# Two chained MLPs on one core: the order of VectorE's two chains, a power-of-two factor, a moved table load, earlier down groups, and a middle tail in PSUM

## The chip, the cores and the metric

The kernel runs on one core of a Trainium2 chip. The time is device microseconds of one execution, the median over several runs. The engines are named as in the profile: PE (TensorE matmuls), PEld (its weight loads), DVE (VectorE), ACT (ScalarE), POOL (GpSimd), SP (SyncE, which issues the loads and stores).

## The reference, cut to what matters

```python
x = taps_mix(x, weight_gen)            # 8192 tokens, 192 wide; softmax over 7 taps
h = x @ w_in1;  g = h - tanh(h);  x = g @ w_out1          # MLP 1, 192 -> 2048 -> 192
h = x @ w_in2                                             # MLP 2, the same sizes
P = a[0] + a[1]*h + a[2]*h*h + a[3]*h*h*h
Q = 1.0 + abs(b[0])*abs(h) + abs(b[1])*h*h
out = (P / (Q + 1e-6)) @ w_out2
```

## The kernel before

The 8192 tokens are cut into 16 blocks of 512. The 2048 hidden columns are cut into 16 chunks of 128, and the 16 chunks into two halves of 8. MLP 2 runs one block behind MLP 1: in step n of the outer loop (18 steps, `body(n)` on each engine), MLP 1 works on block n and MLP 2 on block n-1. The semaphores and the order of the Python code fix everything by hand; each engine executes its list in order.

A half of a step has two phases.

**Phase A** is MLP 1 up: PE computes eight hidden chunks (five matmuls each, lines 387 to 391; called A0 to A7 here), ACT takes tanh (L309), DVE subtracts (L547), ACT casts the high part (`g1_hi`, L315) and POOL makes the low part (`g1_lo`, L258). A2 and A3 write into the two PSUM banks in which MLP 2 of the half before kept its reciprocals, so they wait until its last two chunks are finished. In the first half of a step, MLP 1's result of the block before is split in phase A into the input of MLP 2 (L319 to L323 on ACT, L552 to L559 on DVE); L555 adds the two parts of the tail and L559 subtracts its rounded part. The second half splits the next block's input instead (L286, L287, L469, L471).

**Phase B** is MLP 2, chunk by chunk (c = 0 to 7), with MLP 1 down (L395 to L399) between. For one chunk:

- PE: up(c), lines 387 to 391 with the second weights. It waits for numerator(c-2), since there are two banks.
- ACT: Identity(c) L344 (a[2] and a[3] go in as negatives), Square(c) L347, Abs(c) L348; with Abs done, POOL adds the last two (L265).
- ACT: Ln(c) L357 of the denominator, then Exp(c) L369, which gives 1/Q in PSUM. Both sit one chunk later in ACT's list, behind Abs(c+1). Exp(c) waits for corrected(c-2).
- DVE: product(c) L579 waits for Abs(c), numerator(c) L581 follows it. Then one Newton step two chunks later in DVE's list: quotient(c) L527 waits for Exp(c), scaled(c) L530, corrected(c) L534. So DVE's list in chunk c reads quotient, scaled, corrected of c-2, then product, numerator of c.
- PE: down2(c) L407, four fp32 weight loads and matmuls, waits for corrected(c). Three chunks later in PE's list: behind up(c+3) and the down group of c+3, ahead of up(c+4). The last three chunks' down2 stand in the next phase A, behind A1, A2 and A3.

The Newton steps of chunks 6 and 7 stand in the next phase A, ahead of L547 of its chunk 0 and of its chunk 1. Ln and Exp belong to one activation table set and tanh to another, so ACT loads a table at the start of phase A (ahead of the first tanh) and again in phase B (L353, ahead of the first Ln). LN_SCALE and LN_SHIFT scale the argument of Ln by 2 to the -64 and shift it back in Exp by a bias that Exp reads from a [128,1] tile.

## Time and profile before

| what | value |
|---|---|
| median of 3 runs | 1456.74 us (1456.34 to 1456.78) |
| the profiled execution | 1456.5 us, of which its span 1454.7 us |
| PE busy | 1295.5 us, 89% of the span |
| ACT busy | 1256.0 us, 86% |
| DVE busy | 1163.6 us, 80% |
| POOL busy | 982.7 us, 68% |
| mean granted TensorE clock | 0.992 |

A busy PE is not a PE at its peak, since matmuls overlap in its pipeline. In the timelines the first column is an instruction's start in us from the span's start, the second its duration; in square brackets stand the engine's idle time ahead of it and what ended that. The busy shares are means over two phases with different limits, so they don't say which wait ends last; the timelines of a half do. Steps 1 to 15 have both MLPs (thirty halves), step 0 has MLP 1 alone and step 16 MLP 2 alone.

### The profile page before, as it was taken

What the parts mean: (1) busy time and instruction counts of PE and PEld (TensorE: products, weight loads), DVE (VectorE), ACT (ScalarE), POOL (GpSimd) and SP (SyncE); (2) the same over time, 40 slices, a digit from 0 to 9 for tenths busy, and PEclk for the clock granted to TensorE, in tenths of its full rate; (3) what the DMA queues carried; (4) which work ended last, traced back from release to release, by engine and by line L of the source; (5) the groups of instructions that cost most, each with busy time, mean ns of one, the idle gap of its engine ahead of it and who ended that gap; (6) DMA issues with size and microseconds to landing.
All of it is one profiled execution on the core that took longest, in us unless ns stands there. A gap on an engine that the chain in (4) does not pass through costs nothing.

```text
span 1454.7 us, 20302 instructions
## 1 busy us (share of the span) xinstructions
PE 1295.5 (89%) x6016; PEld 1065.2 (73%) x6016; DVE 1163.6 (80%) x1752; ACT 1256.0 (86%) x1974; POOL 982.7 (68%) x716
## 2 busy tenths in 40 slices
PE   1789999999999999999999999999999999999876
PEld 1568777777877777777777877777787777777754
DVE  7757888778888777888777788777788877788877
ACT  3568999989899898989989899998989989898877
POOL 5487686767768676676867768776776867654422
PEclk9899999999999999999999999999999999999999
DMA  7300010000000000000000001000000000000000
GB/s 190 103 1 31 1 34 9 11 30 11 30 0 11 30 11 30 11 30 0 11 30 11 30 0 41 0 11 30 11 30 0 11 30 11 1 12 1 1 11 12
DMA packets 12256, 31.57 MB, mean 22 GB/s; under 512 B 1220, under 2 KB 7490, under 8 KB 11712
## 3 DMA queue, kind: packets, MB, share of 16 engines
q1 hardware_dynamic: 11936, 31.19, 6.9%
q8 instruction: 15, 0.25, 0.1%
q14 instruction: 17, 0.14, 0.0%
q10 hardware_dynamic: 288, 0.00, 0.0%
HBM read 24.89 MB, written 6.29 MB: 21 GB/s over the span
## 4 chain that ended last, share of the span: by engine, by line
DVE 45%; PE 23%; issue 16%; ACT 11%; POOL 2%; DMA 1%; DVEq 0%; ACTq 0%; SPq 0%; POOLq 0%
DVE work L579 10%; DVE work L581 9%; DVE hid L530 9%; DVE work L527 8%; PE acc L407 7%; PE hid L387 3%; DVE work L534 3%; PE hid L388 3%; PE hid L391 3%; PE hid L389 3%; PE hid L390 3%; DVE in_tail L559 2%; DVE g L547 2%; ACT L353 2%; POOL g_lo L258 2%
## 5 line engine op out<-in xcount | busy, mean ns | idle before, releaser
L265 POOL TENSOR_TENSOR work<-work 128x512 f32<-128x512 f32 x256 | 331.3, 1294 | 232.3 <-ACT work L348 228.3
L258 POOL TENSOR_TENSOR g_lo<-g,g_hi 128x512 fp32r<-128x512 f32 x256 | 335.5, 1322 | 217.7 <-ACT g_hi L315 217.2
L407 PE MATMUL acc<-down,work 128*128 128x192 f32 x2048 | 380.6, 329 | 40.9 <-DVE work L534 40.9
L407 PEld LDWEIGHTS acc<-down,work 128*128 128x128 f32 x2048 | 343.9, 190 | 78.3 <-DVE work L534 43.4
L387 PE MATMUL hid<-in_hi,up_hi 128*128 128x512 f32 x512 | 247.8, 484 | 90.0 <-DVE work L581 54.4
L547 DVE TENSOR_TENSOR g<-hid,g 128x512 f32<-128x512 f32 x256 | 170.5, 685 | 108.1 <-ACT g L309 107.7
L579 DVE TENSOR_TENSOR work<-work,hid 128x512 f32<-128x512 f32 x256 | 174.5, 682 | 100.5 <-ACT work L348 100.1
L309 ACT ACTIVATE g<-hid 128x512 f32<-128x512 f32 x256 | 150.1, 598 | 84.8 <-PE hid L391 53.1
L344 ACT ACTIVATE work<-hid,neg 128x512 f32<-128x512 f32 x256 | 196.6, 768 | 13.9 <-PE hid L391 12.0
L389 PE MATMUL hid<-in_hi,up_lo 128*128 128x512 f32 x512 | 204.7, 400 | 0.0
L388 PE MATMUL hid<-in_lo,up_hi 128*128 128x512 f32 x512 | 204.5, 399 | 0.0
L390 PE MATMUL hid<-in_tail,up_tail_hi 128*128 128x512 f32 x512 | 203.9, 398 | 0.0
L391 PE MATMUL hid<-in_tail,up_tail_lo 128*128 128x512 f32 x512 | 203.6, 398 | 0.0
L315 ACT CAST g_hi<-g 128x512 fp32r<-128x512 f32 x256 | 157.0, 616 | 53.1 <-DVE g L547 53.1
L387 PEld LDWEIGHTS hid<-in_hi,up_hi 128*128 128x128 f32 x512 | 97.4, 190 | 142.2 <-DVE work L581 88.4
L534 DVE SCALAR_TENSOR_TENSOR work<-work,hid 128x512 f32<-128x512 f32 x256 | 176.3, 688 | 28.3
L581 DVE SCALAR_TENSOR_TENSOR work<-work,neg,hid 128x512 f32<-128x512 f32 x256 | 191.4, 748 | 9.1
L527 DVE SCALAR_TENSOR_TENSOR work<-work,hid 128x512 f32<-128x512 f32 x256 | 174.3, 681 | 24.5 <-ACT hid L369 24.5
L530 DVE SCALAR_TENSOR_TENSOR hid<-work,neg,hid 128x512 f32<-128x512 f32 x256 | 191.7, 749 | 0.0
L357 ACT ACTIVATE work<-work,biases 128x512 f32<-128x512 f32 x256 | 185.4, 724 | 2.7
L369 ACT ACTIVATE hid<-work,biases 128x512 f32<-128x512 f32 x256 | 177.3, 692 | 8.3
L348 ACT ACTIVATE work<-hid,absb 128x512 f32<-128x512 f32 x256 | 175.6, 686 | 0.0
(76 smaller groups left out, 1990.5 us busy)
## 6 DMA issues: line engine op xcount, KB each, us to landing
x_rows<-in_x SPq DMA_DIRECT2D x14, 960.0 KB
out<-res SPq DMA_DIRECT2D x16, 384.0 KB, 2.3
work<-in_moe_w_in SPq DMA_DIRECT2D x2, 1024.0 KB, 11.9
work<-in_moe_w_in SPq DMA_DIRECT2D x4, 512.0 KB, 13.0
taps<-in_weight_gen SPq DMA_DIRECT2D x16, 112.0 KB, 2.0
work<-in_moe_w_out SPq DMA_DIRECT2D x1, 1536.0 KB, 19.6
down<-in_moe_w_out SPq DMA_DIRECT2D x1, 1536.0 KB, 9.4
x_rows<-in_x SPq DMA_DIRECT2D x1, 768.0 KB
```

The lines of the kernel that those rows point to most:

```text
L258: nc.gpsimd.tensor_tensor(g1_lo[:, cc, :], g1[:, cc % G_SLOTS, :], g1_hi[:, cc, :].bitcast(F32), ALU.subtract).then_inc(lo1_ready, 1)
L265: nc.gpsimd.tensor_tensor(quad[:, jj % W_SLOTS, :], quad[:, jj % W_SLOTS, :], lin[:, jj % A_SLOTS, :], ALU.add).then_inc(q_ready, 1)
L387: nc.tensor.matmul(h, up_hi[i][:, f], in_hi[i][:, :], start=True, stop=False)
L388: nc.tensor.matmul(h, up_hi[i][:, f], in_lo[i][:, :], start=False, stop=False)
L389: nc.tensor.matmul(h, up_lo[i][:, f], in_hi[i][:, :], start=False, stop=False)
L390: nc.tensor.matmul(h, up_tail_hi[i][:, f], in_tail[i][:, :], start=False, stop=False)
L391: nc.tensor.matmul(h, up_tail_lo[i][:, f], in_tail[i][:, :], start=False, stop=True).then_inc(done, 1)
L407: mm = nc.tensor.matmul(acc2[:, t // 2, t % 2 * D:(t % 2 + 1) * D], acts[:, t * P:(t + 1) * P], down2[:, c, :], start=(c == 0 and t % 2 == ...
L527: nc.vector.scalar_tensor_tensor(out=q, in0=q, scalar=Q0, in1=r, op0=ALU.add, op1=ALU.mult).then_inc(newton_done, 1)
L530: nc.vector.scalar_tensor_tensor(out=r, in0=s, scalar=neg[:, 0:1], in1=r, op0=ALU.add, op1=ALU.mult).then_inc(scaled_done, 1)
L579: nc.vector.tensor_tensor(s, s, h, ALU.mult).then_inc(s2_done, 1)
L581: nc.vector.scalar_tensor_tensor(out=s, in0=s, scalar=neg[:, 1:2], in1=h, op0=ALU.add, op1=ALU.mult).then_inc(num_ready, 1)
```

## The change

Five edits, none of which changes the number of matmuls or of elementwise steps on data:

1. On DVE, the Newton step (`newton`) is split into `quotient`, `scaled` and `corrected`, and from the third chunk of a half on they alternate with `product` and `numerator`. The two Newton steps at the start of phase A stay as they were.
2. The denominator and the numerator are scaled by 2 to the -40 through the coefficients (`neg`, `root`, `biases`), so that Exp has no bias tile and Ln no scale. In the same edit ACT's list in phase B changes: Ln(c-1) now stands between Square(c) and Abs(c), where it stood behind Abs(c).
3. The load of the table set of Ln and Exp moves from phase B into phase A, behind its last tanh and ahead of the last `g1_hi` cast. It is issued in steps 1 to 15 alone.
4. MLP 1 down: from c = 1 on each group stands one chunk earlier in PE's list (c = 1 issues two groups, c = 7 none).
5. The sum of the middle tail (L555) is written back into PSUM, from which L323 and L559 read it.

The core of the diff:

```diff
+                        if has1(n) and has2(n - 1) and cc == HALF:
+                            nc.scalar.preload_act_table_set("natural_log_exp_and_others")
...
                             nc.scalar.activation(quad[:, jj % W_SLOTS, :], h, ACT.Square, scale=root[:, 5:6])
-                            nc.scalar.activation(lin[:, jj % A_SLOTS, :], h, ACT.Abs,
-                                                 scale=absb[:, 0:1]).then_inc(hid2_read, 1)
...
-                        if has2(n - 1) and cc == 1:
-                            nc.scalar.preload_act_table_set("natural_log_exp_and_others")
                         if old:
...
                             nc.scalar.activation(lin[:, jo, :], quad[:, (jj - 1) % W_SLOTS, :], ACT.Ln,
-                                                 bias=biases[:, 0:1], scale=LN_SCALE).then_inc(ln_done, 1)
+                                                 bias=biases[:, 0:1]).then_inc(ln_done, 1)
+                        if new:
+                            nc.scalar.activation(lin[:, jj % A_SLOTS, :], h, ACT.Abs,
+                                                 scale=root[:, 6:7]).then_inc(hid2_read, 1)
...
                             nc.scalar.activation(hid[:, 2 + (cc - 1) % 2, :], lin[:, jo, :], ACT.Exp,
-                                                 bias=biases[:, 1:2], scale=-1.0).then_inc(rec_ready, 1)
+                                                 scale=-1.0).then_inc(rec_ready, 1)
...
-                                nc.scalar.copy(in_tail[1][0:D1, :], mid_tail[:, 1, :]).then_inc(mid_cast, 1)
+                                nc.scalar.copy(in_tail[1][0:D1, :], acc1[0:D1, 1, :]).then_inc(mid_cast, 1)
...
-                            pe.wait_ge(lo1_ready, n * NC + c + 1)
-                            down1_chunk(c, g1_hi[:, cc, :], g1_lo[:, cc, :])
+                            if cc < 2:
+                                mlp1_down(n, half, cc)
+                            if 1 <= cc < HALF - 1:
+                                mlp1_down(n, half, cc + 1)
...
                             if cc >= 2:
-                                newton(n - 1, c - 2)
+                                quotient(n - 1, c - 2)
...
                             nc.vector.tensor_tensor(s, s, h, ALU.mult).then_inc(s2_done, 1)
+                            if cc >= 2:
+                                scaled(n - 1, c - 2)
...
                                                            op0=ALU.add, op1=ALU.mult).then_inc(num_ready, 1)
+                            if cc >= 2:
+                                corrected(n - 1, c - 2)
```

On DVE, one chunk of phase B in the loop. Before, from quotient(c-2) to numerator(c):

```order
L527 SCALAR_TENSOR_TENSOR work<-work,hid 128x512 [waits rec_ready]
L530 SCALAR_TENSOR_TENSOR hid<-work,neg,hid 128x512 [waits num_ready]
L534 SCALAR_TENSOR_TENSOR work<-work,hid 128x512 [waits scaled_done,newton_done]
L578 REGISTER_ALU
L579 TENSOR_TENSOR work<-work,hid 128x512 [waits hid2_read]
L581 SCALAR_TENSOR_TENSOR work<-work,neg,hid 128x512 [waits s2_done]
```

And in the changed kernel, whose lines are quotient L534, product L595, scaled L541, numerator L599, corrected L547:

```order
L534 SCALAR_TENSOR_TENSOR work<-work,hid 128x512 [waits rec_ready]
L594 REGISTER_ALU
L595 TENSOR_TENSOR work<-work,hid 128x512 [waits hid2_read]
L541 SCALAR_TENSOR_TENSOR hid<-work,neg,hid 128x512 [waits num_ready]
L599 SCALAR_TENSOR_TENSOR work<-work,neg,hid 128x512 [waits s2_done]
L547 SCALAR_TENSOR_TENSOR work<-work,hid 128x512 [waits scaled_done,newton_done]
```

The corrected step of chunk c-2 now stands behind product(c), which waits for Abs(c), and behind numerator(c); the five steps and their waits are the same.

On ACT, the end of phase A and the first chunks of phase B in the first half of a step. Before, from the last tanh to the first Exp:

```order
L309 ACTIVATE g<-hid 128x512 [waits lo1_ready,hid1_ready]
L315 CAST g_hi<-g 128x512 [waits down1_done,g1_ready] x2
L344 ACTIVATE work<-hid,neg 128x512 [waits down2_done,hid2_ready]
L347 ACTIVATE work<-hid,root 128x512 [waits g2_ready]
L348 ACTIVATE work<-hid,absb 128x512
L344 ACTIVATE work<-hid,neg 128x512 [waits down2_done,hid2_ready]
L347 ACTIVATE work<-hid,root 128x512 [waits g2_ready]
L348 ACTIVATE work<-hid,absb 128x512
L353 ACT_TABLE_LOAD
L357 ACTIVATE work<-work,biases 128x512 [waits q_ready]
L369 ACTIVATE hid<-work,biases 128x512 [waits g1_ready,ln_done]
```

And in the changed kernel, where tanh is L308, the cast L316, Identity L347, Square L350, Ln L354, Abs L357 and Exp L372:

```order
L308 ACTIVATE g<-hid 128x512 [waits lo1_ready,hid1_ready]
L316 CAST g_hi<-g 128x512 [waits down1_done,g1_ready]
L311 ACT_TABLE_LOAD
L316 CAST g_hi<-g 128x512 [waits down1_done,g1_ready]
L347 ACTIVATE work<-hid,neg 128x512 [waits down2_done,hid2_ready]
L350 ACTIVATE work<-hid,root 128x512 [waits g2_ready]
L357 ACTIVATE work<-hid,root 128x512
L347 ACTIVATE work<-hid,neg 128x512 [waits down2_done,hid2_ready]
L350 ACTIVATE work<-hid,root 128x512 [waits g2_ready]
L354 ACTIVATE work<-work,biases 128x512 [waits q_ready]
L357 ACTIVATE work<-hid,root 128x512
L372 ACTIVATE hid<-work 128x512 [waits g1_ready,ln_done]
```

The load moved ahead of the last cast, and Ln of chunk 0, with its wait for POOL's add (q_ready), moved ahead of Abs of chunk 1.

## Rows read from the trace of the kernel before

**Rows 1.** Busy time of each engine in two stretches: length, PE, PEld, DVE, ACT, POOL, clock, DMA.
```profile
688.16:731.18 43.02, 39.50 (x184) 32.66 (x184) 34.62 (x52) 39.45 (x63) 34.15 (x25) 1.00 0.02 9
1382.38:1416.58 34.20, 24.03 (x104) 17.88 (x105) 26.63 (x40) 27.57 (x42) 10.22 (x8) 0.95 0.03 12
```
**Rows 2.** Timeline of PE: starts and waits in and around one half.
```profile
693.05 0.53 PE L387 MATMUL hid<-in_hi,up_hi 128*128 128x512 f32 x1
...
704.20 0.39 PE L387 MATMUL hid<-in_hi,up_hi 128*128 128x512 f32 x1
...
712.68 1.54 PE L407 MATMUL acc<-down,work 128*128 128x192 f32 x8 [0.74 <-DVE work L534]
713.97 0.50 PE L387 MATMUL hid<-in_hi,up_hi 128*128 128x512 f32 x1
...
717.57 0.53 PE L387 MATMUL hid<-in_hi,up_hi 128*128 128x512 f32 x1
...
731.18 0.50 PE L387 MATMUL hid<-in_hi,up_hi 128*128 128x512 f32 x1 [1.23 <-DVE work L581]
```
**Rows 3.** Timeline of DVE: one chunk of phase B.
```profile
674.25 0.68 DVE L527 SCALAR_TENSOR_TENSOR work<-work,hid 128x512 f32<-128x512 f32 x1
674.85 0.75 DVE L530 SCALAR_TENSOR_TENSOR hid<-work,neg,hid 128x512 f32<-128x512 f32 x1
675.71 0.69 DVE L534 SCALAR_TENSOR_TENSOR work<-work,hid 128x512 f32<-128x512 f32 x1
676.31 0.68 DVE L579 TENSOR_TENSOR work<-work,hid 128x512 f32<-128x512 f32 x1
677.03 0.75 DVE L581 SCALAR_TENSOR_TENSOR work<-work,neg,hid 128x512 f32<-128x512 f32 x1
677.69 0.68 DVE L527 SCALAR_TENSOR_TENSOR work<-work,hid 128x512 f32<-128x512 f32 x1
```
**Rows 4.** Timeline of ACT: one chunk of phase B.
```profile
677.50 0.68 ACT L347 ACTIVATE work<-hid,root 128x512 f32<-128x512 f32 x1
678.07 0.69 ACT L348 ACTIVATE work<-hid,absb 128x512 f32<-128x512 f32 x1
678.64 0.73 ACT L357 ACTIVATE work<-work,biases 128x512 f32<-128x512 f32 x1
679.40 0.69 ACT L369 ACTIVATE hid<-work,biases 128x512 f32<-128x512 f32 x1
680.03 0.76 ACT L344 ACTIVATE work<-hid,neg 128x512 f32<-128x512 f32 x1
680.69 0.67 ACT L347 ACTIVATE work<-hid,root 128x512 f32<-128x512 f32 x1
```
**Rows 5.** Groups of instructions by line: count, busy us, mean ns, idle ahead.
```profile
L265 POOL TENSOR_TENSOR work<-work 128x512 f32<-128x512 f32 x256 | 331.3, 1294 | 232.3 <-ACT work L348 228.3
L559 DVE TENSOR_TENSOR in_tail<-mid_tail,in_tail 64x512 fp32r<-64x512 f32 x16 | 26.5, 1658 | 1.1 <-ACT in_tail L323 0.7
```
**Rows 6.** Timeline of ACT: the last Abs of a half, and its first tanhs.
```profile
684.59 0.69 ACT L348 ACTIVATE work<-hid,absb 128x512 f32<-128x512 f32 x1
...
689.44 1.09 ACT L309 ACTIVATE g<-hid 128x512 f32<-128x512 f32 x2
```
**Rows 7.** Timeline of ACT: the last tanh of phase A, and the first chunks of B.
```profile
701.37 0.61 ACT L309 ACTIVATE g<-hid 128x512 f32<-128x512 f32 x1
702.39 1.22 ACT L315 CAST g_hi<-g 128x512 fp32r<-128x512 f32 x2 [0.40 <-DVE g L547]
703.51 0.77 ACT L344 ACTIVATE work<-hid,neg 128x512 f32<-128x512 f32 x1
...
705.65 0.78 ACT L344 ACTIVATE work<-hid,neg 128x512 f32<-128x512 f32 x1 [0.21 <-PE hid L391]
...
707.61 1.28 ACT L353 ACT_TABLE_LOAD   x1
708.90 0.72 ACT L357 ACTIVATE work<-work,biases 128x512 f32<-128x512 f32 x1
```

More of the change, by code:

```diff
@@ L339, in body @@
                         j = (n - 1) * NC + jj
+                        h = hid[:, cc % 2, :]
                         if new:
-                            h = hid[:, cc % 2, :]
+                            if isinstance(n, int) and n == 1 and jj == 0:
+                                act.wait_ge(root_step, 6)
                             act.wait_ge(hid2_ready, j + 1)
@@ L357, in body @@
                             nc.scalar.activation(lin[:, jo, :], quad[:, (jj - 1) % W_SLOTS, :], ACT.Ln,
-                                                 bias=biases[:, 0:1], scale=LN_SCALE).then_inc(ln_done, 1)
+                                                 bias=biases[:, 0:1]).then_inc(ln_done, 1)
+                        if new:
+                            nc.scalar.activation(lin[:, jj % A_SLOTS, :], h, ACT.Abs,
+                                                 scale=root[:, 6:7]).then_inc(hid2_read, 1)
+                        if half == 1 and cc == 0 and has1(n + 1):
+                            input_high(n + 1)
+                        if old:
                             act.wait_ge(ln_done, j)
@@ L369, in body @@
                             nc.scalar.activation(hid[:, 2 + (cc - 1) % 2, :], lin[:, jo, :], ACT.Exp,
-                                                 bias=biases[:, 1:2], scale=-1.0).then_inc(rec_ready, 1)
-                    if isinstance(n, int) and n == 0 and half == 1 and has1(n + 1):
-                        pass
+                                                 scale=-1.0).then_inc(rec_ready, 1)
             iterations(act, body)
@@ L399, in down1_chunk, with mlp1_down @@
                 nc.tensor.matmul(acc1[:, 1, :], down1_tail[:, c, :], lo, start=False, stop=last).then_inc(down1_done, 1)
+            def mlp1_down(n, half, cc):
+                c = half * HALF + cc
+                if c == 0:
+                    wait(pe, in2_ready, n)
+                pe.wait_ge(lo1_ready, n * NC + c + 1)
+                down1_chunk(c, g1_hi[:, cc, :], g1_lo[:, cc, :])
             def down2_chunk(blk, c):
@@ L520, in _, with quotient, scaled, corrected @@
                                     down1_tail[:, :, 0:D1].bitcast(F32), ALU.subtract).then_inc(down1_ready, 1)
[L522 to L534 removed]
+            def quotient(blk, c):
+                dve.wait_ge(rec_ready, blk * NC + c + 1)
+                q = quad[:, c % W_SLOTS, :]
+                nc.vector.scalar_tensor_tensor(out=q, in0=q, scalar=Q0 * Q_SCALE, in1=hid[:, 2 + c % 2, :], op0=ALU.add,
+                                               op1=ALU.mult).then_inc(newton_done, 1)
+            def scaled(blk, c):
+                dve.wait_ge(num_ready, blk * NC + c + 1)
+                r = hid[:, 2 + c % 2, :]
+                nc.vector.scalar_tensor_tensor(out=r, in0=num[:, c % S_SLOTS, :], scalar=neg[:, 0:1], in1=r,
+                                               op0=ALU.add, op1=ALU.mult).then_inc(scaled_done, 1)
+            def corrected(blk, c):
+                dve.wait_ge(newton_done, blk * NC + c + 1)
+                dve.wait_ge(scaled_done, blk * NC + c + 1)
+                nc.vector.scalar_tensor_tensor(out=num[:, c % S_SLOTS, :], in0=quad[:, c % W_SLOTS, :], scalar=-2.0,
+                                               in1=hid[:, 2 + c % 2, :], op0=ALU.add,
                                                op1=ALU.mult).then_inc(g2_ready, 1)
@@ L542, in body @@
                         if has2(left) and cc < 2:
-                            newton(left, left_c - 2 + cc)
+                            quotient(left, left_c - 2 + cc)
+                            scaled(left, left_c - 2 + cc)
+                            corrected(left, left_c - 2 + cc)
                         if has1(n):
```

37 lines of the change are left out of this document (11 added, 26 removed).

## The prediction, made before the changed kernel was run

> **What bounds the kernel now.** I read the busy shares first. PE, ACT and DVE are all busy over four fifths of the span, so no engine's work alone sets the time; the waits inside a half do. Two windows give the unit: a half of a step, from the start of A1 (the second MLP 1 up group) to the next A1, takes 43.02 us; with MLP 1 gone it takes 34.20 [rows 1]. Then I read the half's timelines. On PE two waits matter: 0.74 us ahead of down2(0), which waits for corrected(0), and 1.23 ahead of the next A1, which waits for numerator(7) [rows 2]. Both are ended by DVE. DVE's chunk takes 3.44 us, from quotient to quotient, and every step follows the one ahead without a wait on another engine: starts 0.60, 0.86, 0.60, 0.72 and 0.66 apart. The 0.86 and 0.72 are longer because the next step needs the result [rows 3]. ACT's chunk takes 3.19: 0.66, 0.57, 0.57, then 0.76 where Exp waits for Ln, then 0.63 [rows 4]. PE needs 3.60 from up(4) to up(5) [rows 2]. So phase B is paced by DVE at its ends and by PE between, a close race.
>
> I cut the half in three: A1 at 688.16 to Identity(0) at 703.51, 15.35 us; Identity(0) to up(4) at 713.97, 10.46; up(4) to A1 at 731.18, 17.21 [rows 1, 2, 7].
>
> **The change part by part.**
>
> **The alternating chains** save DVE time: no step follows its own producer, so the starts are 0.60, 0.60, 0.66, 0.66, 0.60 apart, 3.12 instead of 3.44. This would be worth up to 0.32 a chunk if DVE's pace set the end. But the order also decides when corrected(c-2) is done, and PE's list is in order: down2(c-2) stands between up(c+1) and up(c+2). Before, corrected(c-2) stood ahead of product(c), so it did not need Abs(c). Now it stands behind product(c) and numerator(c). That closes a ring of two chunks: up(c), Identity, Square, Ln(c-1), Abs(c), product(c), scaled(c-2), numerator(c), corrected(c-2), down2(c-2), up(c+2). Its length from rows:
>
> - up's start to Identity's start, 1.45 (704.20 to 705.65) [rows 2, 7];
> - Identity to Square 0.66, Square to Ln 0.57, Ln to Abs 0.62 (Ln's 0.72 less the 0.1 by which neighbours overlap), Abs 0.69 [rows 4]: 2.54;
> - product to scaled 0.60, scaled to numerator 0.66, numerator to corrected 0.66, corrected 0.69 [rows 3]: 2.61;
> - hand-overs between engines, some 0.2 in all (an estimate from the 0.03 to 0.1 gaps of these rows);
> - down2's start to up's, 1.29 (712.68 to 713.97) [rows 2].
>
> The sum is 8.1 per two chunks, where PE's own work takes 7.2 and DVE's 6.2. So PE now waits about 0.9 at every second down2. In the last part of the half: up(4) to up(5) 3.6, up(5) to up(7) 8.1, up(7) to numerator(7)'s end 1.45 + 2.54 + 0.60 + 0.66 + 0.75 and hand-overs, 6.15. That is 17.85 instead of 17.21: **+0.6 a half**. The bounds are -1.6 (five chunks at 0.32, if the ring does not bind) and +1.2 (0.3 more in each round).
>
> **Ln ahead of Abs** hides the 0.76: ACT's chunk falls from 3.19 to about 3.0, with cover to spare. Its price is at the start of phase B, where Abs(1) now waits for Ln(0), and this for POOL's add, 1.29 [rows 5]. From Identity(0) = 0: Abs(0) 1.23 to 1.92; add to 3.3; Ln(0) 3.4; Abs(1) 4.0 to 4.7; Exp(0) 4.6; Identity(2) 5.2; Ln(1) 6.4; Abs(2) 7.0 to 7.7; product(2) 7.75, scaled(0), numerator(2), corrected(0) to 10.3; down2(0) 10.45; up(4) 11.75. Before it was 10.46: **+1.3 a half**, although 1.28 of table load is gone from this stretch. Bounds: 0 (POOL's add counts for nothing) and +2 (the second half of a step has two more casts on ACT and the taps steps on DVE in this place).
>
> **The table load** in front of the last cast: the last tanh starts at 701.37 and Identity(0) at 703.51, 2.14 later, with 0.40 of idle ahead of the two casts [rows 7]. Now tanh to cast 0.50, the cast 0.61, the load 1.3, a cast 0.5: 2.9. **+0.8 a half**. DVE computes L547 of chunk 7 meanwhile, so the lower bound is 0.3. Before, the load began at 707.61, directly behind the Abs that follows Identity(1) (705.65 + 0.66 + 0.57 + 0.69), and Ln started at 708.90, 1.29 after the load began [rows 7]. The Trainium skill's page "ScalarE: Activation LUTs", section "What ACT_TABLE_LOAD costs", states that a switch costs about 1.28 us for the load and 1.38 more for a drain; this trace shows the load alone. By the page the load would cost 2.66 wherever it stands, and my sum, which moves it to the path, would be some 40 us longer.
>
> **Exp without a bias.** Two tanhs, which have no such operand, take 1.09 together, 0.55 each, against Exp's 0.63 to the next start [rows 4, 6]. The gain is 0 to 0.1 a chunk, off the ring; the scaling itself costs nothing outside the set-up.
>
> **The hand-over to phase A.** A3 waits for corrected(7). Take the end of Abs(7) as 0. Before, tanh(0) started at 4.16 (685.28 to 689.44) and A1 at 2.88, and A3 at 693.05 was 4.89 behind A1, just after PE had finished what stands ahead [rows 1, 2, 6]. Now numerator(7) ends sooner, at 2.05, A1 at 2.1. But Exp(7) waits for corrected(5), which ends at 0.04 + 0.60 + 0.66 + 0.66 + 0.69 = 2.65. Then Exp 0.6, the tanh table 1.3, tanh(0) 0.6: 5.2. L547 of chunk 0 stands on DVE ahead of the Newton step of chunk 7, so quotient(7) starts at 5.85, corrected(7) ends at 8.0, A3 starts at 8.1, which is 6.0 behind A1. That is **+1.1 a half**; the bounds are 0 and +1.5.
>
> **Down groups earlier.** One group (five matmuls) moves into PE's waits ahead of up(2) and down2(0). The gain would be up to 1.2 us of PE time later in the half, but there PE now waits in the ring. I take nothing; bounds -1.2 and +0.3.
>
> **Middle tail in PSUM.** L559 takes 1.66 in the mean [rows 5]; reading PSUM like L579 it should take 0.68 [rows 3]. That brings up(0) and L547 of the last two chunks 1.0 sooner in the first half of a step, but PE is then held up by A3's delay and ACT by the load. I take nothing; bounds -1.0 and 0, fifteen times.
>
> **The sum.** 1.1 + 0.8 + 1.3 + 0.6 = 3.8 a half. Thirty halves give 114; the first has no Newton steps left over, -1.1; step 16 has the B parts alone, 2 x 1.9. Together +117 on the profiled 1456.5, **1574 us**; the median of the runs is 1456.74, so the two agree. By the bounds taken together, without their extremes, 1545 to 1605.
>
> **The rivals.**
>
> - **The ring does not bind; DVE's pace decides: faster.** If corrected(c-2) still lands before PE asks, numerator(7) comes five chunks times 0.32 sooner, the old 1.28 load leaves the path, and L559 gives 1.0 in every second half: 2.9 x 30 + 15 = 102 at most, some 1375 to 1440. It decides at 0.9 us: from up(c) to corrected(c-2) the rows make 6.8, and PE has 5.9 of other work there. For it: ACT and DVE both get shorter lists. Against: it takes an error of 0.9 in a sum of eleven measured steps, and the start of phase B would still be late. Chance 0.08.
> - **The gains cover what leaves or enters a stage only in part.** The ring binds, but A3's delay is covered because PE has the moved down group to spare, and the load hides behind L547. Then 0.6 + 1.3 - 0.4 = 1.5 a half, near 1500 to 1540. Chance 0.16.
> - **PE's clock falls.** In the stretch with MLP 2 alone, where PE is busy 24.03 of 34.20 us, the granted clock is 0.95 of the full 2.4 GHz in the mean; in the full half it is 1.00 at 39.50 of 43.02 [rows 1]. With the same work in 47 us, PE is busy 84%. At 0.95 its 39.5 us cost 2 more a half, 1620 to 1640. Chance 0.06.
> - **The load costs the drain as well**, on the moved place: 1.35 x 30 = 40 more, 1614. The row of 1.29 is against it. Chance 0.03.
> - **Gains and losses cancel** within 0.2%, which is what a measurement of this kernel can tell from no change. Chance 0.02.
>
> **How the numbers follow.** The forecast has 0.65, the others as above. The range from 1515 to 1612 holds the forecast and half of the partial case, with the tails of both. Faster by over 0.2% 0.08, within 0.2% 0.02, slower 0.90.
>
> **What would show it.** On PE, a wait ahead of down2 ended by corrected in chunks 3, 5 and 7, some 0.9 each, and up to up in about 8.1 us for two chunks. DVE idle ahead of product, waiting for Abs, in every chunk, where it had none. Ln(0) waiting for POOL's add, and Identity(0) to up(4) in 11.7. A3 some 6 us behind A1. L559 at 0.68. I am wrong if DVE runs at 3.12 a chunk without idle time, if PE never waits for corrected, or if a half takes less than 43 us.

## The result, and the profile of the changed kernel

The changed kernel takes 1600.61 us (1598.12 to 1603.33) against 1456.57 beside it: a ratio of 1.0989, 95% interval 1.097 to 1.1008. Its profiled execution took 1598.12 us with a span of 1596.3, 141.6 longer than the span before. The forecast was 1574 within 1515 to 1612, slower.

No engine has more work on data (6016 matmuls on PE in both), and each is busy for a smaller share: PE 84%, ACT 76%, DVE 71%. Most of the time went into waits; PE's busy time grew too, from 1295.5 to 1345.8 us, in part because its clock was lower (below). The list of waits of the changed kernel (engine and line, what it waited for, us in total, times, longest):

```profile
DVE work L595 <- ACT work L357: 309.4, 207, 5.7
...
PE acc L415 <- DVE work L547: 134.7, 102, 3.3
...
ACT work L354 <- POOL work L264: 29.1, 33, 0.9
```

The first two in the kernel before:

```profile
DVE work L579 <- ACT work L348: 100.1, 50, 4.8
...
PE acc L407 <- DVE work L534: 40.9, 48, 1.9
```

DVE waits for Abs ahead of product (309.4 us in all), PE for corrected ahead of down2 (134.7), and ACT for POOL's add ahead of Ln. These are the three waits that the prediction named. Before, DVE's wait for Abs was there in chunks 0 and 1 of a half alone; now it is in all but chunk 3 (in chunk 2 in 19 of 32 halves), so "in every chunk, where it had none" was nearly right.

The windows of the changed kernel, columns as in [rows 1]: the half from 747.79, two stretches inside the next half, and the first half of step 16.

```profile
747.79:794.38 46.59, 40.75 (x185) 32.31 (x185) 33.01 (x52) 37.81 (x63) 33.67 (x25) 1.00 0.02 8
...
819.00:823.00 4.00, 2.17 (x11) 1.41 (x9) 3.97 (x8) 3.85 (x8) 1.38 (x2) 1.00 0.00 0
823.00:827.00 4.00, 4.00 (x13) 3.73 (x14) 3.59 (x6) 0.58 (x1) 2.68 (x2) 0.57 0.00 0
...
1510.95:1551.45 40.50, 28.35 (x105) 23.38 (x105) 25.69 (x40) 24.37 (x40) 10.18 (x8) 0.79 0.03 10
```

The half that took 43.02 us [rows 1] takes 46.59, at a full clock. Step 16's first half, 34.20 before, takes 40.50 at a mean clock of 0.79.

PE's timeline in that half, as in [rows 2]: A1, A3, down2(0), up(4), down2(2), up(6), down2(4) and the next A1.

```profile
747.79 0.50 PE L388 MATMUL hid<-in_hi,up_hi 128*128 128x512 f32 x1 [0.32 <-DVE work L599]
...
753.77 0.50 PE L388 MATMUL hid<-in_hi,up_hi 128*128 128x512 f32 x1 [0.59 <-DVE work L547]
...
775.35 1.54 PE L415 MATMUL acc<-down,work 128*128 128x192 f32 x8 [1.58 <-DVE work L547]
776.59 0.53 PE L388 MATMUL hid<-in_hi,up_hi 128*128 128x512 f32 x1
...
783.33 1.57 PE L415 MATMUL acc<-down,work 128*128 128x192 f32 x8 [0.46 <-DVE work L547]
784.60 0.53 PE L388 MATMUL hid<-in_hi,up_hi 128*128 128x512 f32 x1
...
791.34 1.57 PE L415 MATMUL acc<-down,work 128*128 128x192 f32 x8 [1.63 <-DVE work L547]
...
794.38 0.51 PE L388 MATMUL hid<-in_hi,up_hi 128*128 128x512 f32 x1 [0.31 <-DVE work L599]
```

From up(4) to up(6) it is 8.01 us (before, 7.24), and the wait of 1.23 for numerator(7) at the half's end is now one of 0.31, because PE itself comes late. A3 follows A1 by 5.98. The down2 between these, of odd chunks, has no wait. The wait ahead of down2(4) is the longest since PE has no down group left in chunk 7.

DVE in the same stretch, as in [rows 3], from quotient(2) to the next quotient:

```profile
778.23 0.68 DVE L534 SCALAR_TENSOR_TENSOR work<-work,hid 128x512 f32<-128x512 f32 x1
780.67 0.69 DVE L595 TENSOR_TENSOR work<-work,hid 128x512 f32<-128x512 f32 x1 [1.76 <-ACT work L357]
781.27 0.75 DVE L541 SCALAR_TENSOR_TENSOR hid<-work,neg,hid 128x512 f32<-128x512 f32 x1
781.93 0.74 DVE L599 SCALAR_TENSOR_TENSOR work<-work,neg,hid 128x512 f32<-128x512 f32 x1
782.59 0.68 DVE L547 SCALAR_TENSOR_TENSOR work<-work,hid 128x512 f32<-128x512 f32 x1
783.19 0.68 DVE L534 SCALAR_TENSOR_TENSOR work<-work,hid 128x512 f32<-128x512 f32 x1
```

The steps do start 0.60 to 0.66 apart, as the change meant them to. But product(4) waits 1.76 for Abs(4); corrected(2), three steps behind it, ends at 783.27, and down2(2) starts at 783.33 and up(6) at 784.60. That is the ring, closed on the trace.

ACT around the start of phase B, as in [rows 7]: a cast, directly behind the last tanh, the table load, the last cast, Identity(0), Ln(0), Exp(0).

```profile
762.54 0.63 ACT L316 CAST g_hi<-g 128x512 fp32r<-128x512 f32 x1
763.18 1.28 ACT L311 ACT_TABLE_LOAD   x1
764.48 0.62 ACT L316 CAST g_hi<-g 128x512 fp32r<-128x512 f32 x1
765.00 0.77 ACT L347 ACTIVATE work<-hid,neg 128x512 f32<-128x512 f32 x1
...
768.31 0.72 ACT L354 ACTIVATE work<-work,biases 128x512 f32<-128x512 f32 x1
...
769.51 0.59 ACT L372 ACTIVATE hid<-work 128x512 f32<-128x512 f32 x1
```

The group of the last tail step, as in [rows 5], where it was 1658 ns:

```profile
L575 DVE TENSOR_TENSOR in_tail<-acc,in_tail 64x512 fp32r<-64x512 f32 x16 | 10.9, 684 | 1.1 <-ACT in_tail L324 0.6
```

### The profile page after: what moved, and what is told of

Its sections match the earlier page's. It is cut to its first block, busy times and chain, and to the rows that moved or that the text cites. A ratio compares the mean times of both kernels' runs of the same rounds, so it can differ in the third digit from the quotient of the medians.

```text
span 1596.3 us, 20302 instructions
## 1 busy us (share of the span) xinstructions
PE 1345.8 (84%) x6016; PEld 1075.7 (67%) x6016; DVE 1126.8 (71%) x1753; ACT 1205.6 (76%) x1972; POOL 975.8 (61%) x716
## 4 chain that ended last, share of the span: by engine, by line
PE 28%; ACT 24%; DVE 23%; issue 18%; POOL 5%; DMA 1%; ACTq 0%; DVEq 0%; POOLq 0%; SPq 0%
PE acc L415 12%; DVE work L547 5%; DVE hid L541 5%; DVE work L595 5%; ACT work L357 5%; ACT work L347 4%; ACT work L350 4%; PE hid L388 3%; ACT work L354 3%; PE hid L389 3%; PE hid L392 3%; PE hid L390 3%; PE hid L391 3%; ACT g_hi L316 2%; ACT g L308 2%
## 5 line engine op out<-in xcount | busy, mean ns | idle before, releaser
L415 PE MATMUL acc<-down,work 128*128 128x192 f32 x2048 | 400.2, 341 | 134.7 <-DVE work L547 134.7
L415 PEld LDWEIGHTS acc<-down,work 128*128 128x128 f32 x2048 | 349.4, 196 | 193.9 <-DVE work L547 152.2
L257 POOL TENSOR_TENSOR g_lo<-g,g_hi 128x512 fp32r<-128x512 f32 x256 | 329.2, 1292 | 242.5 <-ACT g_hi L316 240.6
L595 DVE TENSOR_TENSOR work<-work,hid 128x512 f32<-128x512 f32 x256 | 175.6, 686 | 309.4 <-ACT work L357 309.4
L347 ACT ACTIVATE work<-hid,neg 128x512 f32<-128x512 f32 x256 | 199.6, 780 | 174.3 <-PE hid L392 174.1
L388 PE MATMUL hid<-in_hi,up_hi 128*128 128x512 f32 x512 | 252.3, 493 | 87.9 <-DVE work L599 49.5
L354 ACT ACTIVATE work<-work,biases 128x512 f32<-128x512 f32 x256 | 185.4, 724 | 31.5 <-POOL work L264 29.1
L316 ACT CAST g_hi<-g 128x512 fp32r<-128x512 f32 x256 | 157.8, 616 | 66.9 <-DVE g L563 66.4
L308 ACT ACTIVATE g<-hid 128x512 f32<-128x512 f32 x256 | 149.8, 597 | 62.5 <-PE hid L392 32.4
L541 DVE SCALAR_TENSOR_TENSOR hid<-work,neg,hid 128x512 f32<-128x512 f32 x256 | 191.7, 749 | 0.0
L599 DVE SCALAR_TENSOR_TENSOR work<-work,neg,hid 128x512 f32<-128x512 f32 x256 | 190.0, 742 | 2.3
L547 DVE SCALAR_TENSOR_TENSOR work<-work,hid 128x512 f32<-128x512 f32 x256 | 174.3, 681 | 7.1 <-DVE hid L541 0.5
L357 ACT ACTIVATE work<-hid,root 128x512 f32<-128x512 f32 x256 | 175.8, 687 | 0.0
L350 ACT ACTIVATE work<-hid,root 128x512 f32<-128x512 f32 x256 | 175.1, 684 | 0.0
L534 DVE SCALAR_TENSOR_TENSOR work<-work,hid 128x512 f32<-128x512 f32 x256 | 173.8, 679 | 0.0
```

The lines of the kernel that those rows point to most:

```text
L257: nc.gpsimd.tensor_tensor(g1_lo[:, cc, :], g1[:, cc % G_SLOTS, :], g1_hi[:, cc, :].bitcast(F32), ALU.subtract).then_inc(lo1_ready, 1)
L347: nc.scalar.activation(num[:, jj % S_SLOTS, :], h, ACT.Identity, bias=neg[:, 2:3], scale=neg[:, 3:4])
L357: nc.scalar.activation(lin[:, jj % A_SLOTS, :], h, ACT.Abs, scale=root[:, 6:7]).then_inc(hid2_read, 1)
L388: nc.tensor.matmul(h, up_hi[i][:, f], in_hi[i][:, :], start=True, stop=False)
L415: mm = nc.tensor.matmul(acc2[:, t // 2, t % 2 * D:(t % 2 + 1) * D], acts[:, t * P:(t + 1) * P], down2[:, c, :], start=(c == 0 and t % 2 == ...
L541: nc.vector.scalar_tensor_tensor(out=r, in0=num[:, c % S_SLOTS, :], scalar=neg[:, 0:1], in1=r, op0=ALU.add, op1=ALU.mult).then_inc(scaled_ ...
```

## The experiments

All times are medians beside the kernel before on the same chip (1456.3 to 1457.0). A half is cut as in the prediction; "first" and "second" are the halves of a step.

**Newton step whole again** (the changed kernel with DVE's order undone, the other edits kept).

```diff
                                 quotient(n - 1, c - 2)
+                                scaled(n - 1, c - 2)
+                                corrected(n - 1, c - 2)
...
-                            if cc >= 2:
-                                scaled(n - 1, c - 2)
...
-                            if cc >= 2:
-                                corrected(n - 1, c - 2)
```

> The changed kernel with one thing undone: the Newton step is whole again (quotient, scaled, corrected of chunk c-2 ahead of product(c)); Ln ahead of Abs, the moved table load, the earlier down groups and the PSUM tail stay. Theory (the ring through Abs and the late corrected step is the cost): corrected(c-2) no longer needs Abs(c), so A3 is back at some 4.9 us behind A1, Identity(0) to up(4) falls from 11.6 to about 9.7, DVE paces phase B at 3.44 a chunk, PE's clock stays at full speed in the second halves, a half takes 43 us: 1445 to 1465 us. Rival (Ln ahead of Abs and the table load on the path are the cost): still over 1520 us, and the second halves still lose clock.

Measured 1504.22, ratio 1.033 (1.031 to 1.035). DVE's order thus costs 96 of the 144 us. Identity(0) to up(4) fell to 9.78 in first halves, up(4) to A1 to 17.05. The expectation was some 40 us too low. Most of that lies in second halves at a full clock, which take 45.55 where they took 43.17: A3 comes 5.40 behind A1 instead of 4.90, the load adds 1.3 ahead of Identity(0), and Identity(0) to up(4) takes 11.62 instead of 11.06. The rest is PE's clock: with a group less at the half's end PE waits 2.01 us for numerator(7), and in 9 of 30 halves its clock falls behind that wait, which costs 1.2 to 1.4 us each. PE's timeline of this kernel at an A1, and the windows around it:

```profile
752.46 0.78 PE L388 MATMUL hid<-in_hi,up_hi 128*128 128x512 f32 x1 [2.01 <-DVE work L599]
```
```profile
749.00:753.00 4.00, 1.99 (x8) 1.36 (x7) 3.85 (x7) 3.08 (x6) 3.15 (x3) 0.94 0.00 0
753.00:757.00 4.00, 4.00 (x15) 3.53 (x14) 3.30 (x5) 3.17 (x5) 1.03 (x2) 0.64 0.54 150
```

**DVE's order alone** (the kernel before, with the five steps in the changed order).

```diff
-                                newton(n - 1, c - 2)
+                                quotient(n - 1, c - 2)
...
                             nc.vector.tensor_tensor(s, s, h, ALU.mult).then_inc(s2_done, 1)
+                            if cc >= 2:
+                                scaled(n - 1, c - 2)
...
                                                            op0=ALU.add, op1=ALU.mult).then_inc(num_ready, 1)
+                            if cc >= 2:
+                                corrected(n - 1, c - 2)
```

> The kernel before with the alternating chains alone (quotient, product, scaled, numerator, corrected); ACT's list, the table load, the down groups and the middle tail as before. Theory: the ring is there without Ln in it, so it is 0.6 us shorter than in the changed kernel (about 7.4 instead of 8.0 for two chunks), A3 some 0.7 to 1.1 us later, Identity(0) to up(4) about 12.8 instead of 10.5, since corrected(0) now waits for Abs(2) behind the first Ln and the load: about 2.4 us a half, near 1530 us. Rival (the alternation is a gain of 0.3 a chunk and Ln's place is the cost): under 1440 us.

Measured 1583.1, ratio 1.0866 (1.0844 to 1.0887): the order alone makes nearly the whole loss. At a full clock a half is much as expected, 45.8 us (2.7 more than before), with up(4) to up(6) at 7.40 and Identity(0) to up(4) at 12.7 in first halves. It costs more than expected mainly through PE's clock, which falls in 20 of the 26 halves of steps 2 to 14; such halves take some 47.4, with Identity(0) to up(4) at up to 14.4, and the mean clock is 0.962. The parts are not additive.

**Ln behind Abs again** (the changed kernel with that order undone).

```diff
-                            nc.scalar.activation(lin[:, jo, :], quad[:, (jj - 1) % W_SLOTS, :], ACT.Ln,
-                                                 bias=biases[:, 0:1]).then_inc(ln_done, 1)
                         if new:
                             nc.scalar.activation(lin[:, jj % A_SLOTS, :], h, ACT.Abs,
                                                  scale=root[:, 6:7]).then_inc(hid2_read, 1)
...
+                            nc.scalar.activation(lin[:, jo, :], quad[:, (jj - 1) % W_SLOTS, :], ACT.Ln,
+                                                 bias=biases[:, 0:1]).then_inc(ln_done, 1)
                             act.wait_ge(ln_done, j)
```

> The changed kernel with Ln(c-1) behind Abs(c) again; all else as changed. Theory: the ring loses Ln's 0.62 us (two chunks in about 7.4), Identity(0) to up(4) falls from 11.6 by about 1.3 because Abs(1) and Abs(2) no longer wait for Ln, A3 stays near 6.0 behind A1: some 2.2 us a half above the kernel before, 1515 to 1535 us. Rival (Ln ahead of Abs is the whole cost): under 1460 us.

Measured 1539.23, ratio 1.0564 (1.0526 to 1.0602), a little above the upper end: with Ln out of the ring, up(4) to A1 falls from 17.78 to 16.57 in first halves. A second half takes 47.4 where the clock falls (steps 2 to 13), and 45.8 where it does not (step 1); the expectation had no price for that.

**PE kept busy in second halves** (the changed kernel with eight small matmuls on the identity ahead of down2(0), into a part of PSUM that nothing reads).

```diff
+                        if half == 1 and has1(n) and has2(n - 1) and cc == LAG2:
+                            for _ in range(8):
+                                nc.tensor.matmul(acc2[:, 0, 2 * D:], ident[:, :], ident[:, :], start=False,
+                                                 stop=False, skip_group_check=True)
```

> The changed kernel with eight 128x128 fp32 matmuls of the identity into columns of a PSUM bank that nothing reads, in the second half of steps 1 to 15, on PE ahead of down2(0), where it waits 1.8 us in the changed kernel's trace. It adds work and takes no wait away. Theory (seven of fifteen second halves lose 1.6 us each because the granted clock falls behind PE's waits in that place): the clock stays at full speed there, all second halves take 47.6 us, and the time falls by some 8 to 12 us against the changed kernel. Rival (the slow down2 has another cause than the idle time): second halves of 49.2 us stay, and the time is the same or some us longer.

Measured 1586.21, ratio 1.089 (1.0872 to 1.0908): 14 us less with more work on PE. Every second half of steps 1 to 13 now takes 47.6, where 7 of them had taken 49.2; first halves stay at 46.6. The changed kernel's PE timeline shows what this removed, in the second half whose windows stand above:

```profile
822.94 2.79 PE L415 MATMUL acc<-down,work 128*128 128x192 f32 x8 [1.83 <-DVE work L547]
825.27 0.88 PE L388 MATMUL hid<-in_hi,up_hi 128*128 128x512 f32 x1
```

down2(0) takes 2.79 us instead of 1.54, just when DVE has delivered what PE waited 1.83 us for.

**down2 one chunk later on PE** (the changed kernel, all five edits kept).

```diff
-LAG2 = 3
+LAG2 = 4
```

> The changed kernel with down2 of a chunk one chunk later in PE's list (behind up(c+4) instead of up(c+3)); all else as changed. If the ring of two chunks through corrected(c-2) and down2(c-2) sets the pace of phase B, this opens it: up(c) to up(c+2) should fall from 8.0 to PE's 7.2 us, the waits of PE for corrected in chunks 3, 5 and 7 should go, and up(4) to the next A1 should be near 16.9 to 17.3 instead of 17.8. The late start and the table load stay. A half near 44 to 44.5 us and 1485 to 1515 us in all. If the ring is not the cause and the late steps of ACT or DVE are, the time stays within 10 us of 1600.

Measured 1541.92, ratio 1.0588 (1.0572 to 1.0604). The ring is open, as expected: up(4) to A1 takes 17.02, Identity(0) to up(4) 9.66 in first halves. But the expectation lacked the price: a fourth down2 now stands in phase A, PE gets to A1 sooner and waits longer, and Identity(0) comes 18.8 us behind A1 instead of 17.2. In step 15's first half, where the clock does not fall, it comes 18.2 behind; so some 1.0 is the fourth down2, and 0.6 the clock, which falls in 26 of 30 halves. PE at an A1, and the window from there to A3 (an MLP 1 up, two down2 and A2):

```profile
861.81 0.79 PE L388 MATMUL hid<-in_hi,up_hi 128*128 128x512 f32 x1 [2.20 <-DVE work L599]
```
```profile
861.81:868.23 6.42, 6.42 (x26) 5.72 (x27) 5.63 (x9) 4.21 (x7) 2.33 (x2) 0.74 0.52 170
```

**Both orders undone** (the changed kernel with the two diffs of "Newton step whole again" and "Ln behind Abs again" together; scaling, load, down groups and tail kept).

> The changed kernel with the Newton step whole again and Ln behind Abs again; kept are the scaling (Exp without bias), the moved table load, the earlier down groups and the tail in PSUM. With the Newton step whole alone the time was 1504, 47 over the kernel before. If Ln ahead of Abs is what is left of the loss (it delays Abs by Ln's wait for POOL, and so product, numerator and tanh), this gives 1465 to 1485, the rest being the load's 0.8 us a half. If the earlier down groups are (PE runs out of work at the end of a half and waits 2 us for numerator(7), behind which its clock fell), the time stays at 1495 to 1510.

Measured 1481.9, ratio 1.0178 (1.0162 to 1.0194), inside the first theory's range, but not by its cause alone. At a full clock second halves take 44.87, 1.7 more than before, and first halves 42.15, 0.9 less; and in 11 of 15 first halves the clock falls behind the wait of 2.0 us at A1, for 1.6 us each. The two orders together are worth 119 of the 144 us.

**Scaling and tail alone** (that kernel, with the load and the down groups as before).

```diff
-                        if has1(n) and has2(n - 1) and cc == HALF:
-                            nc.scalar.preload_act_table_set("natural_log_exp_and_others")
...
+                        if has2(n - 1) and cc == 1:
+                            nc.scalar.preload_act_table_set("natural_log_exp_and_others")
...
-                            if cc < 2:
-                                mlp1_down(n, half, cc)
-                            if 1 <= cc < HALF - 1:
-                                mlp1_down(n, half, cc + 1)
+                            mlp1_down(n, half, cc)
```

> The kernel before with two edits alone: the scaling by a power of two (Exp without a bias tile, Ln without a scale) and the middle tail in PSUM. The prediction put both at nothing, with bounds of -1.0 us in every first half for the tail (15 us in all) and 0 to -0.1 a chunk off the path for Exp: 1456, between 1441 and 1457. If Exp's bias was on the path of corrected(0) and of the tanh table, 0.1 to 0.2 us in each half more, down to 1436.

Measured 1446.95, ratio 0.993 (0.9917 to 0.9944): faster than the kernel before. A first half takes 42.36 instead of 43.02, a second half, which has no middle tail, 43.15 against 43.18. So the gain is most likely the tail's, 0.66 x 15 = 9.9 us, beside 9.3 measured; the tail was not run alone. Exp without a bias takes 602 ns instead of 692 in the mean, and the time shows nothing of it.

**The table load alone** (the kernel before, with the load moved).

```diff
+                        if has1(n) and has2(n - 1) and cc == HALF:
+                            nc.scalar.preload_act_table_set("natural_log_exp_and_others")
...
-                        if has2(n - 1) and cc == 1:
-                            nc.scalar.preload_act_table_set("natural_log_exp_and_others")
```

> The kernel before with the table load alone moved behind the last tanh. The prediction charged 0.8 us a half for it on the way from A1 to Identity(0), and took 1.28 from the start of phase B, where only 0.74 of PE's wait for corrected(0) can be given back. So +0.1 a half if both hold: 1456 to 1465. If the load costs its place and gives nothing back (PE's down group covers Ln): 1475 to 1485. If a drain of 1.3 us comes with it in the new place: 1495 to 1500.

Measured 1472.91, ratio 1.0114 (1.0098 to 1.0129), between the first two ranges. In both halves A3 to Identity(0) grows by 1.3, the load's whole length (16.70 less 4.90 is 11.80 in first halves, where it was 10.46; 11.30 in second halves, where it was 10.00). First halves get it back: Identity(0) to up(4) falls from 10.46 to 9.43, up(4) to A1 from 17.21 to 16.54. Second halves get nothing back (11.05 and 17.21), and their A3 comes 5.40 behind A1 instead of 4.90, so they take 44.95 in place of 43.17. ACT and DVE there:

```profile
752.83 1.28 ACT L312 ACT_TABLE_LOAD   x1
754.13 0.62 ACT L317 CAST g_hi<-g 128x512 fp32r<-128x512 f32 x1
```
```profile
756.89 0.69 DVE L579 TENSOR_TENSOR work<-work,hid 128x512 f32<-128x512 f32 x1 [4.14 <-ACT work L350]
...
762.41 0.68 DVE L527 SCALAR_TENSOR_TENSOR work<-work,hid 128x512 f32<-128x512 f32 x1
```

Between product(0) and quotient(0) DVE works without a gap on product(1), both numerators, the next block's input and its taps: 5.52 us, and 5.53 in the kernel before. There the old load lay beside DVE's own work and cost nothing.

In four second halves (steps 2, 5, 8, 11) the clock fell behind PE's wait of 1.81 us ahead of up(2). The second halves of steps 8 and 9, with such a fall and without:

```profile
738.25:783.20 44.95, 41.71 (x192) 34.71 (x193) 35.66 (x57) 39.29 (x63) 29.49 (x22) 0.96 0.07 24
...
825.88:870.84 44.96, 40.72 (x192) 33.45 (x192) 35.66 (x57) 39.27 (x63) 29.51 (x22) 1.00 0.08 24
```

They take the same time: there the fall costs nothing.

**The down groups alone** (the kernel before, with them earlier).

```diff
...
-                            down1_chunk(c, g1_hi[:, cc, :], g1_lo[:, cc, :])
+                            if cc < 2:
+                                mlp1_down(n, half, cc)
+                            if 1 <= cc < HALF - 1:
+                                mlp1_down(n, half, cc + 1)
```

> The kernel before with the earlier MLP 1 down groups alone. Phase B is paced by DVE there, so the group fills PE's wait ahead of down2(0) and leaves PE without it at the end: up(4) to the next A1 stays at 17.2 us, and PE's wait for numerator(7) grows from 1.2 to some 2.0 to 2.4. Theory: behind a wait of that length the granted clock falls, as in the runs with this edit, and A3 comes 6.5 instead of 4.9 us behind A1 in some or all halves; 1457 if in none, 1505 if in all, most likely 1470 to 1490. Rival, that the clock falls only together with the load's move: 1450 to 1458.

Measured 1494.28, ratio 1.0256 (1.024 to 1.0271). Up(4) to A1 stays at 17.21 and PE's wait grows from 1.23 to 2.01. In 23 of 30 halves A3 then comes 6.4 to 6.6 behind A1, in the rest 4.9 (2.35 in step 1's first half, which has no down2 there): 23 x 1.6 = 37 us, the whole loss. PE at one such A1, and the windows ahead of it and behind it:

```profile
615.25 0.50 PE L387 MATMUL hid<-in_hi,up_hi 128*128 128x512 f32 x1 [2.01 <-DVE work L588]
```
```profile
611.25:615.25 4.00, 2.00 (x10) 1.32 (x8) 3.85 (x7) 3.85 (x7) 3.47 (x3) 1.00 0.00 0
615.25:619.25 4.00, 4.00 (x12) 3.57 (x13) 3.79 (x7) 2.99 (x4) 0.77 (x2) 0.57 0.00 0
619.25:623.25 4.00, 4.00 (x23) 3.55 (x22) 1.96 (x3) 2.18 (x4) 1.96 (x2) 1.00 0.00 0
```

PE does 12 instructions in the four us behind the wait and 23 in the next four.

**Scaling, tail and load** (the kernel with both orders undone, and the down groups as before).

```diff
-                            if cc < 2:
-                                mlp1_down(n, half, cc)
-                            if 1 <= cc < HALF - 1:
-                                mlp1_down(n, half, cc + 1)
+                            mlp1_down(n, half, cc)
```

> The kernel before with the scaling (no bias in Exp), the tail in PSUM and the moved table load; the Newton step, Ln and the down groups stand as before. If the edits add up, the load's 16.6 us stand on top of 1447: 1462 to 1466, and against the run that has the earlier down groups besides (1482) the groups cost 16 to 20, by the clock. If the load is what lets the clock fall, this stays near 1480.

Measured 1483.14, ratio 1.0181 (1.0166 to 1.0197). The edits do not add up: the load brings 36 us here and 16.6 alone. No A1 is disturbed now, but up(2), which waits for numerator(0), is, in 11 of 15 first halves:

```profile
542.18 0.68 PE L387 MATMUL hid<-in_hi,up_hi 128*128 128x512 f32 x1 [2.19 <-DVE work L595]
```
```profile
542.00:546.00 4.00, 3.82 (x10) 3.01 (x11) 3.50 (x6) 3.05 (x6) 4.00 (x3) 0.57 0.00 0
```

The other four first halves are not slowed, though step 4's has a wait of 2.20 at the same place. So the wait alone doesn't decide. About 17 of the 36 us lie behind these falls (0.9 in the half itself and some 0.6 in the next, eleven times). Most of the rest is in second halves: where no fall came ahead of it, in step 4, one takes 44.88, against 43.15 with scaling and tail alone.

**corrected between product and numerator** (scaling and tail alone, with a third order on DVE).

```diff
                                 quotient(n - 1, c - 2)
                                 scaled(n - 1, c - 2)
-                                corrected(n - 1, c - 2)
...
                             nc.vector.tensor_tensor(s, s, h, ALU.mult).then_inc(s2_done, 1)
+                            if cc >= 2:
+                                corrected(n - 1, c - 2)
```

> The kernel before with the scaling and the tail in PSUM, and another order on DVE: quotient(c-2), scaled(c-2), product(c), corrected(c-2), numerator(c). No step stands right behind one that it needs, so DVE's chunk should fall from 3.44 towards 3.12 us, as in the change; but corrected(c-2) waits for Abs(c) and one step only, so the way from up(c) to up(c+2) through down2 is 1.45 + 1.9 + 1.3 + 1.3 and hand-overs, some 6.2 us, under PE's 7.2. If the change's order is slow because of that ring, this order is free of it: up(4) to up(6) 7.2, up(4) to the next A1 16.3 to 17.0, 1420 to 1440. If any order that puts corrected behind product is slow (through Exp, which waits for corrected), up(4) to up(6) is 7.6 or more and the time 1460 to 1530.

Measured 1460.97, ratio 1.0029 (1.0019 to 1.0039), above the 1420 to 1440 expected; against 1446.95 with the whole Newton step, 14 us more. The later part is as expected, without the ring: up(4) to up(6) 7.27, up(4) to A1 16.39, chunk after chunk at PE's 3.64. But Identity(0) to up(4) grows by 0.95 and 0.80, and A3 comes 5.47 behind A1, not 4.89, since A1 is earlier and corrected(7) not by as much. DVE and PE at the start of phase B (product(2), corrected(0); down2(0)):

```profile
626.51 0.69 DVE L592 TENSOR_TENSOR work<-work,hid 128x512 f32<-128x512 f32 x1 [0.50 <-ACT work L350]
627.12 0.68 DVE L543 SCALAR_TENSOR_TENSOR work<-work,hid 128x512 f32<-128x512 f32 x1
```
```profile
627.94 1.54 PE L414 MATMUL acc<-down,work 128*128 128x192 f32 x8 [1.32 <-DVE work L543]
```

Even one step that waits for Abs, set ahead of corrected(0), is paid for where PE is already waiting.

**The first Newton step whole, the later ones split** (from the kernel above).

```diff
+                            if cc == 2:
+                                corrected(n - 1, c - 2)
...
                             nc.vector.tensor_tensor(s, s, h, ALU.mult).then_inc(s2_done, 1)
-                            if cc >= 2:
+                            if cc >= 3:
                                 corrected(n - 1, c - 2)
```

> The kernel with corrected between product and numerator, but with the first Newton step of a half (chunk 0, at c = 2) whole, ahead of product(2), as in the kernel before. There, corrected(0) behind product(2) cost 0.8 to 0.95 us between Identity(0) and up(4), and the later chunks gained 0.8 between up(4) and the next A1. If the start's loss is the wait for Abs(2) alone, it goes: Identity(0) to up(4) 10.0 and 11.1 us in the two halves of a step, up(4) to A1 still 16.4, a half 42.1 and 42.9, 1432 to 1442, faster than the kernel before. If the delay only moves to down2(1), up(4) to A1 grows to 17.2 again and the time is 1447 to 1461.

Measured 1442.24, ratio 0.9904 (0.9888 to 0.9921), the fastest here, at the upper edge of the first range. Identity(0) to up(4) is back at 10.05 and 11.04; up(4) to A1 is 16.7, so 0.3 of the start's delay did move on. On PE the waits ahead of down2(0) and the next A1, 0.74 and 1.23 in the kernel before [rows 2], are:

```profile
618.53 1.54 PE L414 MATMUL acc<-down,work 128*128 128x192 f32 x8 [0.32 <-DVE work L543]
...
636.52 0.50 PE L387 MATMUL hid<-in_hi,up_hi 128*128 128x512 f32 x1 [0.36 <-DVE work L598]
...
641.99 0.51 PE L387 MATMUL hid<-in_hi,up_hi 128*128 128x512 f32 x1 [0.29 <-DVE work L543]
```

The last line is A3, which now waits for corrected(7) and comes 5.47 behind A1. So the 0.5 us that the alternation gains between up(4) and A1 is paid back ahead of A3, and a half is as long as with scaling and tail alone. The first half of step 8, first in that kernel and then in this one:

```profile
682.56:724.92 42.36, 39.53 (x185) 32.66 (x185) 33.67 (x52) 38.53 (x63) 33.66 (x25) 1.00 0.02 9
...
679.66:722.07 42.41, 40.02 (x185) 32.55 (x185) 33.14 (x52) 38.45 (x63) 33.75 (x25) 1.00 0.02 9
```

Second halves take 43.15 and 43.14. Of the 6.5 us by which this profiled execution is shorter than that one, 0.3 lie in steps 1 to 15, 2.3 ahead of A1 of step 1, where the edit changes nothing, and 3.9 in step 16. There, with MLP 2 alone, up(5) to up(7) falls from 6.88 to 6.22 in the first half; but the mean clock of the step differs too, 0.93 against 0.88, so the alternation's own gain there is not separated.

## Why the prediction held, point by point

The direction, the mechanism and the range were right; the number was 27 us low. The prediction's terms for one half, beside the halves at full clock that begin at 747.79 and at 890.21, each less its like in the kernel before (from 688.16 and from 731.18):

| term | forecast | first half | second half |
|---|---|---|---|
| A3 behind A1 | +1.1 | +1.09 | +1.07 |
| A3 to Identity(0), the load | +0.8 | +0.77 | +1.31 |
| Identity(0) to up(4) | +1.3 | +1.13 | +1.48 |
| up(4) to the next A1, the ring | +0.6 | +0.57 | +0.57 |
| sum | +3.8 | +3.56 | +4.43 |

The rounds of the ring are the smallest of the four. The late A3 and the late start of phase B, 2.2 to 2.6 us a half together, come for the most part from the same move of corrected behind product, at places where PE was already waiting or had just finished what stands ahead: with both orders undone A3 comes 4.90 behind A1 at a full clock and Identity(0) to up(4) takes 9.44 in first halves; with Ln's alone undone, 5.98 and 10.92.

- **The ring** was sized at 8.1 us for two chunks and measures 8.01. With DVE's order and Ln's undone, 119 us go; with Ln alone out of it, or with down2 a chunk later, up(4) to A1 falls by 1.21 and 0.76. Its waits lie at one down2 in two, those that PE issues in chunks 3, 5 and 7, as forecast; they are 1.58, 0.46 and 1.63 where 0.9 each was expected.
- **The start of phase B.** Ln(0) starts 3.31 behind Identity(0) (forecast 3.4), down2(0) 10.35 (forecast 10.45). The second half's +1.48 is within the bounds that the casts and taps steps there were given.
- **The table load** alone costs 1.3 in either half, not 0.8. My sum let it use ACT's wait of 0.40 ahead of the casts [rows 7]; but the load stands behind the first of the two, and where that wait is there, the load cannot fill it. In the changed kernel's first half the wait is gone, the cast starts 0.49 behind the last tanh, and the term comes out at 0.77; in the second half it is 1.31. So the 0.8 was met in first halves alone, and there because other edits had taken the wait away. That no drain comes with it is shown: the cast starts 1.30 behind the load. This differs from what the Trainium skill's page "ScalarE: Activation LUTs" ("What ACT_TABLE_LOAD costs") adds for a drain, 1.38 us, and the trace decides.
- **The middle tail** was taken at nothing, with a bound of -1.0 a first half. L575 takes 0.68, as forecast, and the edit with the scaling gives 0.66 in each first half.
- **The down groups** were taken at nothing with bounds of -1.2 and +0.3. That bound failed: alone they cost 37 us, through PE's clock. In the changed kernel PE comes to A1 late and waits 0.31 there; no run takes the groups out of it alone. Beside scaling, tail and load they made no difference: 1481.9 with them, 1483.1 without.
- **Step 16** is the term that was mis-sized. It had 3.8 us; from its first up to the end of the span the time grew by 13.0 (72.32 to 85.37). I had used the ring's price against PE's 7.2, but without MLP 1 the pace was DVE's, 3.44 a chunk. Up(5) to up(7) takes 8.12 there, against 6.88, and the clock is 0.79 in the first half where it was 0.95. How much of the 13.0 is the ring's and how much the clock's, no run separates.
- **PE's clock** was a rival at 0.06, spread over all halves. It came in part: first halves took 46.5 to 46.6 from step 2 on, but in the profiled execution 7 of 15 second halves took 49.2 us instead of 47.6, and the filler on PE gave 14 us back.

So of the 141.6 us, first halves have 14 x 3.56 and 0.66 for step 1's, which has no Newton steps left over, 50.5; the falling clock has 7 x 1.62 = 11, step 16 has 13, and the rest, 67, is second halves at 4.4 each. The forecast was 27 short of the median through the clock, step 16 and the second halves.

## What to carry to other kernels

Before two chains are alternated on an in-order engine to hide latency, follow the step that moves behind a wait to the engine that needs it: a step that stood free of the new wait may close a ring through another engine's list, and the ring, not the engine's pace, then sets the time. At the start of a stage and at its end, where the other engine waits already, the delay is paid in full, and that was the larger part here. An order without the ring and with the stage's first step left early (corrected one place later, the first Newton step whole) lost nothing, 0.9904 of the kernel before; but 0.993 of that is scaling and tail, and what it gained at a half's end it gave back ahead of A3. And work that is moved earlier into an engine's waits is missing at the next wait.

## What the runs showed of the hardware that was not expected

- Behind a wait of PE of 1.8 to 2.2 us the granted clock often fell: over the next 4 us its mean was 0.57 to 0.64 of 2.4 GHz, that is mostly the lower level of 1.2 GHz: behind A1 in 23 of 30 halves with the down groups alone (wait 2.01), behind up(2) in 11 of 15 first halves with scaling, tail and load (2.19), behind down2(0) in 7 of 15 second halves of the changed kernel (1.83). In the rows above PE had been busy 1.99 and 2.00 of the four us ahead, and in the changed kernel 2.17. In the kernel before, with 1.23 us at A1, the clock stayed at 1.00 in each half of steps 2 to 14. The same wait (2.20, step 4, with scaling, tail and load) is found without a fall; what decides between them stays open.
- A fall of the clock can make a gain on paper into a loss. Both edits that let PE come sooner to a wait it cannot shorten paid for it in each half where it fell: the down groups about 1.6 us, down2 a chunk later 0.5 to 0.6 (46.7 against 46.2 in second halves, 45.5 against 44.9 in first). Eight useless matmuls made the changed kernel 14 us faster.
- Not every fall costs time: with the load alone, four second halves with a fall took 44.93 to 44.95 us, the others of steps 2 to 13 44.92 to 44.98.
